# Two iterations behind instead of one: the theta step of a software-pipelined kernel moves, and gets a second PSUM bank

## The chip, the cores and the metric

The kernel runs on one core of a Trainium2 chip. The metric is device time in microseconds (us) for one execution. TensorE (PE in the profile) multiplies matrices into the eight banks of PSUM; its weight loads are listed apart as PEld. VectorE is DVE, ScalarE is ACT, GpSimd is POOL, and SyncE (SP) issues most DMAs. Each engine takes its instructions in the order in which they are written, and the engines meet at semaphores.

## The reference

Three layers run after one another on 2 batches of 768 tokens. An attention with a decaying state (8 heads of 64) gives x, 768 x 512 per batch. A mixing layer turns x by angles theta, mixes over tokens and applies a channel matrix. A gated layer follows. Cut to what matters here:

```python
state = gamma * state + einsum('bhd,bhe->bhde', k[:, :, t], v[:, :, t])
y[:, :, t] = scale * einsum('bhd,bhde->bhe', q[:, :, t], state)
...
theta = x @ w_theta
zr, zi = x * np.cos(theta), x * np.sin(theta)
y = einsum('ts,bsd->btd', w_tok_r, zr) + einsum('ts,bsd->btd', w_tok_i, zi)
u = x + y
x = u + np.maximum(u @ w_ch, 0.0)
...
h = gelu(x @ w_in); u, v = h[..., :512], h[..., 512:]
v_n = (v - mean(v)) / sqrt(var(v) + 1e-6) * g_ln
x = x + (u * (einsum('ts,bsd->btd', w_sg, v_n) + b_sg)) @ w_out
```

## The kernel before

The tokens are cut into 12 chunks of 128 (NCH = 12, six for each batch, CHUNKS = 6). The kernel has two parts.

The first part is a loop over the chunks, written for each engine apart. TensorE's iteration i issues, in this order: `scores(i)` (L349: scores of the chunk into banks 0 and 1), `delta(i)` (L364: what the chunk adds to the state, into bank 2; not for the last chunk of a batch), `x_rows(i - 1)` (L403: four transposes of the chunk before into bank 6), `carried(i)` (L380: the part of the output that comes from the state, into the pair of banks `ypair`; not for the first chunk of a batch), `theta(i - 1)` (L416: 12 matmuls of 512 columns, x and w_theta being split in two parts each, into bank 7), and `outputs(i)` (L390: the part that comes from the chunk itself, onto `ypair`).

ACT's iteration stores the finished output of a chunk (`store_x`, L547 as `xh` and L548 as `x`), stores the transposed rows (`xn`, L556), rounds theta to whole turns (`to_whole`, L562 and L564), and takes sine and cosine (L570, L579). DVE masks the scores (`mask`, L687, two halves as `am`), scales the state (L697), splits x (`split_x`, L678, which writes `xl`), takes the fraction of a turn (`fraction`, L718, which reads the theta bank) and its size (L725) and multiplies x by the sine (`zi`, L710). Between the two halves of `mask(i, ...)` on DVE stands `split_x(i - 1)`. In iteration 0 only, DVE also splits w_theta (L668). POOL scales q and k (L809, L821) and multiplies x by the cosine (`zr`, L828). `carried(i)` waits until ACT has stored the output of chunk i - 1, since `ypair` exists once; `x_rows(i - 1)` waits for the same store, and `theta(i - 1)` for `xl` of chunk i - 1 and for the fraction of chunk i - 2.

The second part is a row of wide phases (`wide`, L442): mix, ch, in_v, in_u, sg and out, for each batch. Mix takes 12 tiles (zr and zi of six chunks); a tile is split into two parts on ACT (L589) and DVE (L705) into a ring of five, and meets eight banks with three matmuls of 384 columns each. Token weights are split on ACT (L605) and POOL (L834). In iteration 12, in which there are no scores any more, the first four banks of the first mix tile (HEAD = 4) stand on TensorE ahead of `x_rows(11)` and `theta(11)`; after them come the other four, of which bank 7 is that of theta and waits for the last fraction.

Of the kernel before, what the change touches and what calls it, by code (L numbers as in the profile page):

```python
# [9 lines left out]
ACT = mybir.ActivationFunctionType  # L10
# [5 lines left out]
def build(nc, qT, kT, k, v, w_theta, w_tok_rT, w_tok_iT, w_ch, w_in, w_sgT, b_sg, w_out,  # L16
# [24 lines left out]
    with ctx:  # L41
# [89 lines left out]
        banks += [ctx.enter_context(nc.psum_tensor(f"bank{n}", [P, BANK], F32)) for n in range(6, 8)]  # L131
        bank_delta, bank_warm, bank_xn, bank_theta = banks[2], banks[3], banks[6], banks[7]

# [204 lines left out]
        def _(pe):  # L338
# [67 lines left out]
            def theta(i):  # L406
                pe.wait_ge(xh_ready, i + 1)
                pe.wait_ge(xl_ready, i + 1)
                if i == 0:
                    pe.wait_ge(wtheta_ready, DT)  # L410
                if i >= 1:
                    pe.wait_ge(frac_ready, i)
                for m in range(DT):
                    hi, lo = xh[:, i % 2, m * P:(m + 1) * P], xl[:, i % 2, m * P:(m + 1) * P]
                    for n, (a, w) in enumerate(((hi, wtheta_hi), (hi, wtheta_lo), (lo, wtheta_hi))):
                        mm = pe.matmul(bank_theta[:, :], a, w[:, m, :], start=(m == 0 and n == 0),  # L416
                                       stop=(m == DT - 1 and n == 2))
                mm.then_inc(theta_done, 1)

            def wide(p, begun=0, only=None):  # L420


# [28 lines left out]
                def wait_bank(n):  # L451
                    if n in p.before:
                        by, count = p.before[n]
                        pe.wait_ge(evac_sem[by], count)
                    elif n < 2:
                        pe.wait_ge(masked, 2 * NCH)
                    elif n == 2:
                        pe.wait_ge(state_ready, B * (CHUNKS - 1))
                    elif n in (4, 5):
                        pe.wait_ge(x_stored, NCH)  # L460
                        pe.wait_ge(xh_ready, NCH)
                    elif n == 6:
                        pe.wait_ge(xn_stored, NCH)
                    elif n == 7:
                        pe.wait_ge(frac_ready, NCH)

                if only:
                    wait_tile(0)
                    for n in range(only):
                        wait_bank(n)  # L470
                        part(0, n)
                    return
                for k in range(p.k - 2):
                    wait_tile(k)
                    for n in range(begun if k == 0 else 0, p.n_banks):
                        if k == 0:
# [22 lines left out]

            HEAD = 4  # L500
            for i in range(NCH + 1):
                if i < NCH:
                    scores(i)
                    if i % CHUNKS < CHUNKS - 1:
                        delta(i)
                else:
                    wide(phases[0], only=HEAD)
                if i >= 1:
                    x_rows(i - 1)
                if i < NCH:  # L510
                    carried(i)
                if i >= 1:
                    theta(i - 1)
                if i < NCH:
                    outputs(i)

            wide(phases[0], begun=HEAD)
            for p in phases[1:]:
                wide(p)
# [11 lines left out]
        def _(act):  # L531
# [26 lines left out]
            def to_whole(i):  # L558
                act.wait_ge(theta_done, i + 1)
                if i >= 1:  # L560
                    act.wait_ge(frac_ready, i)
                act.activation(whole[:, :], bank_theta[:, :], ACT.Copy, bias=ROUND, scale=INV_2PI).then_inc(rounded, 1)  # L562
                act.wait_ge(rounded, i + 1)
# [42 lines left out]

            for i in range(NCH + 1):
                if i >= 1:
                    store_x(i - 1)
                if i >= 2:  # L610
                    sine(i - 2)
                if i >= 1:
                    store_xn(i - 1)
                if i >= 2:
                    cosine(i - 2)
                if i >= 1:
                    to_whole(i - 1)
                if 3 <= i < 3 + PRE:
# [36 lines left out]
        def _(dve):  # L655
# [56 lines left out]
            def fraction(i):  # L712

                dve.wait_ge(whole_ready, i + 1)
                if i >= 2:
                    dve.wait_ge(sin_ready, i - 1)
                    dve.wait_ge(size_ready, i - 1)
                dve.scalar_tensor_tensor(frac[:, i % 2, :], bank_theta[:, :], INV_2PI, whole[:, :],  # L718
                                         ALU.mult, ALU.subtract).then_inc(frac_ready, 1)
# [7 lines left out]

            for i in range(NCH + 1):
                if i >= 2:
                    fraction(i - 2)  # L730
                if i < NCH:
                    mask(i, 0)
                if i >= 1:
                    split_x(i - 1)
# [4 lines left out]
                if i == 0:  # L739
                    split_wtheta()  # L740
                if i >= 2:
                    magnitude(i - 2)
                    imaginary(i - 2)
                if i == NCH - 1:
# [52 lines left out]
        def _(pool):  # L797
# [52 lines left out]
            scale_k(0)  # L850
            for i in range(NCH + 1):
                if i + 1 < NCH:
                    scale_q(i + 1)
                    scale_k(i + 1)
                if 3 <= i < 3 + PRE:
                    split_weight(i - 3)
                if i >= 2:
                    real(i - 2)
            for n in range(PRE, YDEAD):
# [53 lines left out]
```

## Time and profile before

| | |
|---|---|
| median of 3 runs | 388.15 us (387.07 to 388.25) |
| the profiled execution | 385.92 us, span of its instructions 384.2 us |
| TensorE matmuls busy | 369.8 us (96% of the span) |
| TensorE weight loads busy | 343.6 us (89%) |
| DVE, ACT, POOL busy | 186.9, 132.1, 112.7 us |
| mean granted clock of TensorE | 0.996 |

The times of the trace count from the first instruction of the span. Busy shares are means over both parts of the kernel; matmuls overlap each other and their ends are modelled, so where matmuls follow one another the distance from start to start tells more than the duration. In rows of the timeline the bracket at the end names how long the engine had been idle and what released it; where it says "issue", the profile shows no releaser.

### The profile page before, as it was taken

How to read it: one execution, taken by the hardware profiler on the slowest of the kernel's cores; microseconds unless marked ns; L12 is line 12 of the kernel's file. 1: busy time of each engine (PE TensorE's matmuls, PEld its weight loads, DVE VectorE, ACT ScalarE, POOL GpSimd, SP SyncE). 2: the span in 40 equal slices, each digit the busy share in tenths (PEclk: the TensorE clock that was granted, in tenths of full speed). 3: DMA queues.
4: the chain of work that ended last, by engine and by line, in shares of the span. 5: the costliest groups of instructions: out<-in, count | busy, mean ns of one | idle time of the engine just before them, and what ended most of it. 6: DMA issues, size and time to landing. Idle time of an engine off the chain costs nothing.

```text
span 384.2 us, 6030 instructions
## 1 busy us (share of the span) xinstructions
PE 369.8 (96%) x2490; PEld 343.6 (89%) x2490; DVE 186.9 (49%) x267; ACT 132.1 (34%) x213; POOL 112.7 (29%) x82
## 2 busy tenths in 40 slices
PE   6799899998999999999999999999999999999996
PEld 4577677777899999999999998899899999999996
DVE  3846866747579324211264642550461229167514
ACT  3266456557564211111222412437136211212100
POOL 4634885451589510000015330019115000000000
PEclk9899999999999999999999999999999999999999
DMA  8934544550044310000002230004100000000314
GB/s 287 389 117 164 155 123 135 183 201 6 23 142 138 112 55 2 0 2 0 2 0 86 66 124 2 0 0 138 55 2 0 0 2 0 3 1 2 123 43 164
DMA packets 15292, 29.21 MB, mean 76 GB/s; under 512 B 1824, under 2 KB 4000, under 8 KB 15264
## 3 DMA queue, kind: packets, MB, share of 16 engines
q1 hardware_dynamic: 14544, 27.92, 22.0%
q10 hardware_dynamic: 720, 0.89, 0.7%
q8 instruction: 20, 0.33, 0.4%
q14 instruction: 8, 0.07, 0.1%
HBM read 25.67 MB, written 3.15 MB: 75 GB/s over the span
## 4 chain that ended last, share of the span: by engine, by line
PE 86%; issue 4%; POOL 4%; DVE 3%; ACT 1%; DMA 1%; ACTq 0%; POOLq 0%; DVEq 0%
PE bank L442 53%; PE ypair L442 18%; PE bank L416 8%; PE ypair L390 2%; PE bank L349 2%; DVE wtheta_lo L668 1%; PE bank L403 1%; DMA table<-in_tables 1%; PE ypair L380 1%; PE bank L364 1%; POOL ks L821 1%; POOL zr L828 1%; POOL wtok L834 1%; POOL qs L809 1%; DVE xl L678 1%
## 5 line engine op out<-in xcount | busy, mean ns | idle before, releaser
L442 PE MATMUL bank<-wtok,ring 128*128 128x384 f32 x432 | 79.5, 335 | 0.6 <-DVE frac L718 0.5
L442 PEld LDWEIGHTS bank<-wtok,ring 128*128 128x128 f32 x432 | 75.0, 188 | 1.7 <-DVE frac L718 0.8
L442 PE MATMUL bank<-wsg_hi,ring 128*128 128x384 f32 x144 | 38.3, 334 | 0.0
L834 POOL TENSOR_TENSOR win_lo<-stage,win_hi 128x512 fp32r<-128x512 f32 x8 | 13.2, 1660 | 74.6 <-ACT win_hi L605 74.6
L705 DVE TENSOR_TENSOR ring<-x,ring 128x768 fp32r<-128x768 f32 x16 | 18.4, 1154 | 31.3 <-ACT ring L589 31.3
L589 ACT ACTIVATE ring<-x 128x768 fp32r<-128x768 f32 x16 | 13.5, 846 | 46.3 <-PE bank L442 46.3
L834 POOL TENSOR_TENSOR wtok<-stage,wtok 128x768 fp32r<-128x768 f32 x12 | 25.6, 2161 | 10.2 <-ACT wtok L605 10.2
L442 PE MATMUL ypair<-wtok,ring 128*128 128x384 f32 x144 | 28.5, 334 | 0.0
L705 DVE TENSOR_TENSOR ring<-zi,ring 128x512 fp32r<-128x512 f32 x12 | 16.2, 1369 | 22.7 <-ACT ring L589 22.7
L442 PEld LDWEIGHTS bank<-wsg_hi,ring 128*128 128x128 f32 x144 | 26.2, 188 | 0.0
L442 PEld LDWEIGHTS ypair<-wtok,ring 128*128 128x128 f32 x144 | 25.3, 188 | 0.1
L828 POOL TENSOR_TENSOR zr<-xn,cos 128x512 f32<-128x512 f32 x12 | 17.0, 1417 | 25.3 <-ACT cos L579 25.3
L442 PE MATMUL bank<-ring,wch_hi 128*128 128x384 f32 x96 | 24.4, 334 | 0.0
L442 PE MATMUL bank<-ring,win_hi 128*128 128x384 f32 x96 | 24.4, 334 | 0.0
L442 PE MATMUL bank<-ring,wout_hi 128*128 128x384 f32 x96 | 24.3, 334 | 0.0
L416 PE MATMUL bank<-wtheta_hi,xh 128*128 128x512 f32 x48 | 19.8, 413 | 4.5 <-DVE xl L678 2.7
L442 PE MATMUL bank<-wsg_lo,ring 128*128 128x384 f32 x72 | 24.0, 334 | 0.0
L705 DVE TENSOR_TENSOR ring<-zr,ring 128x512 fp32r<-128x512 f32 x12 | 15.2, 1293 | 16.0 <-ACT ring L589 15.9
L718 DVE SCALAR_TENSOR_TENSOR frac<-bank,whole 128x512 f32<-128x512 f32 x12 | 8.3, 692 | 29.1 <-ACT whole L564 29.1
L809 POOL TENSOR_TENSOR qs<-q_in,qdec 128x512 f32<-128x512 f32 x12 | 16.6, 1383 | 14.9 <-PE ypair L390 9.4
L442 PE MATMUL bank<-win_hi,ring 128*128 128x512 f32 x64 | 20.7, 390 | 0.0
L705 DVE TENSOR_TENSOR ring<-vg,ring 128x512 fp32r<-128x512 f32 x12 | 8.0, 690 | 24.1 <-ACT ring L589 24.1
(108 smaller groups left out, 755.0 us busy)
## 6 DMA issues: line engine op xcount, KB each, us to landing
q_in<-in_qT SPq DMA_DIRECT2D x12, 256.0 KB, 3.5
kT_in<-in_kT SPq DMA_DIRECT2D x12, 256.0 KB, 4.2
outT<-x SPq DMA_DIRECT2D x16, 192.0 KB, 1.8
k_in<-in_k SPq DMA_DIRECT2D x11, 256.0 KB, 4.5
v_in<-in_v SPq DMA_DIRECT2D x11, 256.0 KB, 2.7
stage<-in_w_tok_rT SPq DMA_DIRECT2D x6, 384.0 KB, 5.2
stage<-in_w_tok_iT SPq DMA_DIRECT2D x6, 384.0 KB, 3.0
stage<-in_w_sgT SPq DMA_DIRECT2D x6, 384.0 KB, 2.9
```

Of the source, the lines that this page charges most:

```text
L349: mm = pe.matmul(banks[r][:, p * P:(p + 1) * P], kT_in[rs, slot, p * P:(p + 1) * P], qs[rs, i % 2, p, :], start=True, stop=True)
L364: mm = pe.matmul(bank_delta[r * HD:(r + 1) * HD, p * HD:(p + 1) * HD], ks[:, i % 2, h * HD:(h + 1) * HD], v_in[:, i % IN_SLOTS, h * HD:(h ...
L380: pe.matmul(ypair[o * HD:(o + 1) * HD, r, j * P:(j + 1) * P], st[rs, (i - 1) % CHUNKS % 2, p, :], qs[rs, i % 2, p, :], start=(j == 0), sto ...
L390: mm = pe.matmul(ypair[o * HD:(o + 1) * HD, r, j * P:(j + 1) * P], v_in[:, slot, h * HD:(h + 1) * HD], am[:, i % 2, r, 2 * j + o, :], star ...
L416: mm = pe.matmul(bank_theta[:, :], a, w[:, m, :], start=(m == 0 and n == 0), stop=(m == DT - 1 and n == 2))
L442: mm = pe.matmul(banks[n][:, 0:cols], still[a], move[w], start=(k == 0 and j == 0), stop=(k == p.k - 1 and j == 2))
L589: act.activation(ring[:, r % RING, 0, 0:src.shape[1]], src, ACT.Copy).then_inc(split_hi, 1)
L705: dve.tensor_tensor(ring[:, r % RING, 1, 0:n], src, ring[:, r % RING, 0, 0:n], ALU.subtract).then_inc(split_lo, 1)
L718: dve.scalar_tensor_tensor(frac[:, i % 2, :], bank_theta[:, :], INV_2PI, whole[:, :], ALU.mult, ALU.subtract).then_inc(frac_ready, 1)
L809: pool.tensor_tensor(qs[:, i % 2, :, :], q_in[:, slot, :].rearrange("p (m t) -> p m t", m=PAIRS), qdec[:, :, :], ALU.mult).then_inc(q_read ...
L828: pool.tensor_tensor(zr[:, i, :], xn[:, i % 2, :], cos[:, i % 2, :], ALU.mult).then_inc(zr_ready, 1)
L834: pool.tensor_tensor(lo, stage[:, (n + DT) % STAGE, 0:src.shape[1]], hi, ALU.subtract).then_inc(w_ready, 1)
```

## The change

TensorE's loop gets one iteration more (NCH + 2), and in iteration i it issues `x_rows(i - 2)` and `theta(i - 2)` in place of those of i - 1. The steps on ACT, DVE and POOL that follow from theta move by one iteration likewise: sine, cosine, `to_whole`, the store of the rows, `fraction`, `magnitude`, `imaginary` and `real`. The store of x and `split_x` stay one iteration behind the scores. Theta alternates between bank 7 and bank 3, which served only the warm-up; `theta(i)` so waits for the fraction of chunk i - 2, not i - 1. The four banks of wide work in iteration 12 are gone: the first mix tile is issued whole, behind the last theta, and its bank 3 waits for a fraction as well.

```diff
-        bank_delta, bank_warm, bank_xn, bank_theta = banks[2], banks[3], banks[6], banks[7]
+        bank_delta, bank_warm, bank_xn = banks[2], banks[3], banks[6]
+        bank_theta = [banks[3], banks[7]]
...
-                if i >= 1:
-                    pe.wait_ge(frac_ready, i)
+                if i >= 2:
+                    pe.wait_ge(frac_ready, i - 1)
...
+                    elif n == 3:
+                        pe.wait_ge(frac_ready, NCH - 1)
...
-            HEAD = 4
-            for i in range(NCH + 1):
+            for i in range(NCH + 2):
                 if i < NCH:
                     scores(i)
                     if i % CHUNKS < CHUNKS - 1:
                         delta(i)
-                else:
-                    wide(phases[0], only=HEAD)
-                if i >= 1:
-                    x_rows(i - 1)
+                if i >= 2:
+                    x_rows(i - 2)
                 if i < NCH:
                     carried(i)
-                if i >= 1:
-                    theta(i - 1)
+                if i >= 2:
+                    theta(i - 2)
                 if i < NCH:
                     outputs(i)
...
-            for i in range(NCH + 1):
-                if i >= 1:
+            for i in range(NCH + 2):
+                if 1 <= i <= NCH:
                     store_x(i - 1)
-                if i >= 2:
-                    sine(i - 2)
-                if i >= 1:
-                    store_xn(i - 1)
-                if i >= 2:
-                    cosine(i - 2)
-                if i >= 1:
-                    to_whole(i - 1)
+                if i >= 3:
+                    sine(i - 3)
+                if i >= 2:
+                    store_xn(i - 2)
+                if i >= 3:
+                    cosine(i - 3)
+                if i >= 2:
+                    to_whole(i - 2)
...
-            for i in range(NCH + 1):
-                if i >= 2:
-                    fraction(i - 2)
+            for i in range(NCH + 2):
+                if i >= 3:
+                    fraction(i - 3)
                 if i < NCH:
                     mask(i, 0)
-                if i >= 1:
+                if 1 <= i <= NCH:
                     split_x(i - 1)
```

On TensorE at the start of the loop, before, iteration 1 runs from the scores of chunk 1 over the transposes (L403) and theta (L416) of chunk 0 to its outputs (L390):

```order
L349 MATMUL bank<-qs,kT_in 128x128 x8
L364 MATMUL bank<-v_in,ks 64x64 x8
L403 MATMUL bank<-ident,x 128x128 x4
L380 MATMUL ypair<-qs,st 64x128 x8
L416 MATMUL bank<-wtheta_hi,xh 128x512
L416 MATMUL bank<-wtheta_lo,xh 128x512
L416 MATMUL bank<-wtheta_hi,xl 128x512
...
L390 MATMUL ypair<-am,v_in 64x128 x8
```

In the change, from the outputs of chunk 1 on, on the same engine (L391 is `outputs(1)`, L350 and L365 belong to chunk 2, L404 and L417 to chunk 0):

```order
L391 MATMUL ypair<-am,v_in 64x128 x8
L350 MATMUL bank<-qs,kT_in 128x128 x8
L365 MATMUL bank<-v_in,ks 64x64 x8
L404 MATMUL bank<-ident,x 128x128 x4
L381 MATMUL ypair<-qs,st 64x128 x8
L417 MATMUL bank<-wtheta_hi,xh 128x512
L417 MATMUL bank<-wtheta_lo,xh 128x512
L417 MATMUL bank<-wtheta_hi,xl 128x512
```

The first theta has moved behind the outputs of chunk 1 and behind the scores, delta and carried part of chunk 2.

At the end of the loop, before, TensorE goes from `outputs(11)` (L390) to 12 wide matmuls (L442), then to the transposes and theta of chunk 11, then to the rest of the wide work:

```order
L390 MATMUL ypair<-am,v_in 64x128 x8
L442 MATMUL bank<-wtok,ring 128x384 x12
L403 MATMUL bank<-ident,x 128x128 x4
L416 MATMUL bank<-wtheta_hi,xh 128x512
...
L442 MATMUL ypair<-wtok,ring 128x384 x6
```

In the change the left-out rows below hold the rest of theta(10) and all of `x_rows(11)` and `theta(11)`:

```order
L391 MATMUL ypair<-am,v_in 64x128 x8
L404 MATMUL bank<-ident,x 128x128 x4
L417 MATMUL bank<-wtheta_hi,xh 128x512
...
L442 MATMUL bank<-wtok,ring 128x384 x12
L442 MATMUL ypair<-wtok,ring 128x384 x6
```

Two thetas with their transposes now stand between the last outputs and the wide work, and no wide matmul stands ahead of them.

## Rows read from the trace of the kernel before

**Rows 1.** Busy time in the middle of the loop (columns: length, engines, PEclk, DMA).

```profile
core 0: us, PE busy (x) PEld busy (x) DVE busy (x) ACT busy (x) POOL busy (x), PEclk, DMA share, GB/s
50.00:94.00 44.00, 41.08 (x464) 32.02 (x460) 27.87 (x43) 26.09 (x46) 21.79 (x18) 1.00 0.43 139
```

**Rows 2.** Timeline, start of the loop: start us, duration us, instruction, idle before.

```profile
9.07 1.01 PE L364 MATMUL bank<-v_in,ks 128*64 128x64 f32 x16 [1.77 <-POOL ks L821]
...
10.46 5.49 DVE L668 TENSOR_TENSOR wtheta_lo<-stage,wtheta_hi 128x512 fp32r<-128x512 f32 x4
...
14.39 0.66 PE L403 MATMUL bank<-ident,x 128*128 128x128 f32 x4
...
17.32 0.68 DVE L687 TENSOR_TENSOR am<-bank,cmask 128x512 f32<-128x512 f32 x1
...
17.50 0.47 PE L416 MATMUL bank<-wtheta_hi,xh 128*128 128x512 f32 x1 [1.85 <-DVE xl L678]
...
20.43 1.09 PE L390 MATMUL ypair<-am,v_in 128*64 128x128 f32 x16
```

**Rows 3.** Timeline, iteration 2, a regular one.

```profile
21.45 1.16 PE L349 MATMUL bank<-qs,kT_in 64*128 64x128 f32 x16
22.55 0.69 PE L364 MATMUL bank<-v_in,ks 128*64 128x64 f32 x16
23.16 0.66 PE L403 MATMUL bank<-ident,x 128*128 128x128 f32 x4
...
23.27 1.24 DVE L678 TENSOR_TENSOR xl<-x,xh 128x512 fp32r<-128x512 f32 x1
...
23.75 0.67 PE L380 MATMUL ypair<-qs,st 64*64 64x128 f32 x16
...
24.61 0.47 PE L416 MATMUL bank<-wtheta_hi,xh 128*128 128x512 f32 x1 [0.20 <-issue]
```

**Rows 4.** Timeline of TensorE, iterations 4, 5, 6 and 11.

```profile
35.68 1.16 PE L349 MATMUL bank<-qs,kT_in 64*128 64x128 f32 x16
...
39.31 0.47 PE L416 MATMUL bank<-wtheta_hi,xh 128*128 128x512 f32 x1 [0.27 <-issue]
...
43.25 1.16 PE L349 MATMUL bank<-qs,kT_in 64*128 64x128 f32 x16
45.35 0.66 PE L403 MATMUL bank<-ident,x 128*128 128x128 f32 x4 [0.94 <-ACT x L548]
...
46.86 0.47 PE L416 MATMUL bank<-wtheta_hi,xh 128*128 128x512 f32 x1 [0.26 <-issue]
...
50.82 1.16 PE L349 MATMUL bank<-qs,kT_in 64*128 64x128 f32 x16
...
54.08 0.47 PE L416 MATMUL bank<-wtheta_hi,xh 128*128 128x512 f32 x1 [0.89 <-DVE xl L678]
...
86.43 1.16 PE L349 MATMUL bank<-qs,kT_in 64*128 64x128 f32 x16
...
88.83 0.66 PE L403 MATMUL bank<-ident,x 128*128 128x128 f32 x4 [1.24 <-ACT x L548]
...
90.02 0.50 PE L416 MATMUL bank<-wtheta_hi,xh 128*128 128x512 f32 x1
```

**Rows 5.** Timeline of TensorE's weight loads, end of the loop.

```profile
94.00 2.04 PEld L442 LDWEIGHTS bank<-wtok,ring 128*128 128x128 f32 x12 [0.17 <-issue]
...
99.17 1.12 PEld L442 LDWEIGHTS ypair<-wtok,ring 128*128 128x128 f32 x6
...
101.63 2.56 PEld L442 LDWEIGHTS bank<-wtok,ring 128*128 128x128 f32 x15 [0.81 <-DVE frac L718]
...
111.14 2.04 PEld L442 LDWEIGHTS bank<-wtok,ring 128*128 128x128 f32 x12 [0.43 <-DVE ring L705]
```

**Rows 6.** Busy time and granted clock in stretches of the start, columns as in rows 1.

```profile
9.27:12.67 3.40, 2.87 (x34) 2.46 (x32) 2.61 (x4) 1.95 (x4) 2.12 (x2) 0.50 1.06 387
...
16.08:19.49 3.41, 1.99 (x9) 1.68 (x10) 2.25 (x4) 0.00 (x0) 0.77 (x1) 1.00 0.98 367
```

More of the change, by code:

```diff
@@ L415, in theta, with wide @@
                     for n, (a, w) in enumerate(((hi, wtheta_hi), (hi, wtheta_lo), (lo, wtheta_hi))):
-                        mm = pe.matmul(bank_theta[:, :], a, w[:, m, :], start=(m == 0 and n == 0),
+                        mm = pe.matmul(bank_theta[i % 2][:, :], a, w[:, m, :], start=(m == 0 and n == 0),
                                        stop=(m == DT - 1 and n == 2))
                 mm.then_inc(theta_done, 1)
-            def wide(p, begun=0, only=None):
+            def wide(p):
                 def part(k, n):
@@ L465, in wait_bank @@
                         pe.wait_ge(frac_ready, NCH)
[L467 to L472, printed above, removed]
                 for k in range(p.k - 2):
                     wait_tile(k)
-                    for n in range(begun if k == 0 else 0, p.n_banks):
+                    for n in range(p.n_banks):
                         if k == 0:
@@ L505, in _ @@
                         delta(i)
-                else:
-                    wide(phases[0], only=HEAD)
-                if i >= 1:
-                    x_rows(i - 1)
+                if i >= 2:
+                    x_rows(i - 2)
                 if i < NCH:
                     carried(i)
-                if i >= 1:
-                    theta(i - 1)
+                if i >= 2:
+                    theta(i - 2)
                 if i < NCH:
                     outputs(i)
-            wide(phases[0], begun=HEAD)
-            for p in phases[1:]:
+            for p in phases:
                 wide(p)
@@ L561, in to_whole @@
                     act.wait_ge(frac_ready, i)
-                act.activation(whole[:, :], bank_theta[:, :], ACT.Copy, bias=ROUND, scale=INV_2PI).then_inc(rounded, 1)
+                act.activation(whole[:, :], bank_theta[i % 2][:, :], ACT.Copy, bias=ROUND, scale=INV_2PI).then_inc(rounded, 1)
                 act.wait_ge(rounded, i + 1)
@@ L717, in fraction @@
                     dve.wait_ge(size_ready, i - 1)
-                dve.scalar_tensor_tensor(frac[:, i % 2, :], bank_theta[:, :], INV_2PI, whole[:, :],
+                dve.scalar_tensor_tensor(frac[:, i % 2, :], bank_theta[i % 2][:, :], INV_2PI, whole[:, :],
                                          ALU.mult, ALU.subtract).then_inc(frac_ready, 1)
@@ L740, in _ @@
                     split_wtheta()
-                if i >= 2:
-                    magnitude(i - 2)
-                    imaginary(i - 2)
+                if i >= 3:
+                    magnitude(i - 3)
+                    imaginary(i - 3)
                 if i == NCH - 1:
@@ L850, in _ @@
             scale_k(0)
-            for i in range(NCH + 1):
+            for i in range(NCH + 2):
                 if i + 1 < NCH:
@@ L856, in _ @@
                     split_weight(i - 3)
-                if i >= 2:
-                    real(i - 2)
+                if i >= 3:
+                    real(i - 3)
             for n in range(PRE, YDEAD):
```

## The prediction, made before the changed kernel ran

> **What bounds the kernel now.** I read the busy time by stage first. In the middle of the loop TensorE is busy for 41.08 of 44 us, while DVE has 27.87, ACT 26.09 and POOL 21.79 [rows 1]. So TensorE is the bound of the loop, and no other engine has less than 16 us of room. What can be won there is the time in which TensorE stands still inside an iteration. The wide part after the loop is not touched by the change, but for its first tile.
>
> Then I read one regular iteration in the timeline [rows 3]. From start to start, scores to delta takes 22.55 - 21.45 = 1.10 us, delta to the transposes 0.61, transposes to the carried part 0.59, and the carried part to theta 0.86. The last one is too long. In iteration 11, where nothing is waited for, transposes, carried part and theta follow in 90.02 - 88.83 = 1.19 us [rows 4], which leaves 1.19 - 0.59 = 0.60 for the last step. The missing 0.26 is a wait that the row calls "issue": the split of x (`xl`) ends at 23.27 + 1.24 = 24.51 and theta starts at 24.61 [rows 3]. Theta uses an `xl` that was made in the same iteration, and just misses it.
>
> Four iterations are longer. In 4, 5 and 11 ACT has weights or ring tiles to split, so the store of x comes late, and the transposes and then theta wait; in 6 theta waits 0.89 us for `xl` [rows 4].
>
> Last I read both ends. At the start theta stands at 17.50 after 1.85 us of idling, because DVE splits w_theta from 10.46 to 15.95 before it can mask chunk 1 [rows 2]. At the end, the wide matmuls wait 0.81 us for the last fraction and 0.43 us for a split tile [rows 5].
>
> **The change part by part.** No matmul is added or removed, and no DMA. Every step keeps its price; only waits go or come.
>
> The loop. In the change, `theta(i - 2)` and `x_rows(i - 2)` find their inputs made in the iteration before, so both waits go. What stays is the wait of `carried(i)` for the store of x of chunk i - 1, as `ypair` exists once; the transposes now stand before that wait and cover 0.59 us of it. From scores to theta a full iteration then takes 1.10 + 0.61 + 0.59 + 0.60 = 2.90 us, against 24.61 - 21.45 = 3.16. Iterations 2, 3, 7, 8, 9 and 10 are of this kind: 6 x 0.26 = 1.56 us. Iteration 4 took 39.31 - 35.68 = 3.63 and falls to 2.90: 0.73 us (0.32 at the transposes, the rest at theta). In iteration 5, x is stored for a start at 45.35 in any case [rows 4]; the scores end their 1.10 at 44.35 and the transposes 0.59 later at 44.94, so the carried part starts at 45.35 and theta at 45.95 instead of 46.86: 0.91. Iteration 6 has no carried part: 54.08 - 50.82 = 3.26 becomes 1.10 + 0.61 + 0.59 = 2.30: 0.96. In iteration 11 the carried part starts at 88.83 and theta at 89.43 instead of 90.02: 0.59. The sum is 1.56 + 0.73 + 0.91 + 0.96 + 0.59 = 4.75 us. If only the idle times that the rows name are taken (6 x 0.20 in the regular iterations; 0.32 + 0.27; 0.94 + 0.26; 0.89; 1.24; less what comes back at the carried part, 0.41 in iteration 5 and 0.65 in 11) it is 4.1, which is my lower bound.
>
> The start. Here the change loses. The outputs of chunk 1 no longer wait behind theta, but behind the second half of the mask, which ends at 17.32 + 0.68 = 18.00; with the 0.1 us that such a hand-over takes (24.51 to 24.61) they start at 18.1 instead of 20.43 [rows 2, 3]. That is 2.3 us earlier, but with the transposes (0.59) and theta (20.43 - 17.50 = 2.93) of chunk 0 undone, 3.5 us of work. The stage is 1.2 us behind. The idling grows: the carried part starts at 14.39 in place of the transposes and ends 0.60 later, so TensorE stands still from 15.0 to 18.1, some 3.1 us, against 1.85.
>
> The clock. The granted clock was 0.50, TensorE's lower level of 1.2 GHz, from 9.27 to 12.67, a stretch of 3.40 us [rows 6]. Before it fell, the engine had run the scores of chunk 0 and stood idle for 1.77 us [rows 2]; before it rose, it had been at work for 2.87 us of the stretch. The later gap, of 1.85 us, was followed by theta, and the clock of 16.08 to 19.49 is 1.00 [rows 6]. So a gap of this size can cost the clock or not, and in the change the later gap grows to 3.1 us, longer than either, with outputs and scores behind it in place of theta. I count one more low stretch of 3.4 us, at about 19.5. All of it would be filled with work at half speed, so it costs 3.4 / 2 = 1.7 us. The bounds are 0 and 1.7.
>
> The Trainium skill, TensorE: Matmul & The Clock Gate, Part 1 (the HAM clock gate), tells that the clock is halved by idleness and given back by activity, and its section on HAM oscillation reckons the penalty as throttled time times (1 - 1.2/2.4). With the 3.40 us of the row this is an estimate of 1.7 us, and it speaks against a change that lengthens an early gap.
>
> The end. Before, from the first wide weight load to the load of tile 3 it is 111.14 - 94.00 = 17.1 us [rows 5]. In that time stand 12 + 60 = 72 wide matmuls, each 2.04 / 12 = 0.17, so 12.2 us, and one theta with transposes. In the change there stand two thetas with transposes, 2 x (0.59 + 2.93) = 7.0, and the same 72: 19.3 us, of which 3.5 are the work that was left over at the start. So 15.8 against 17.1: 1.3 us won, if no wait is left. It can be so. The fraction of chunk 11 frees bank 7 at 101.63, 2.46 us after theta's last weight load ended at 99.17; in the change seven banks of three matmuls, 3.6 us, stand ahead of bank 7. Tile 3 was ready 111.14 - 99.17 = 12.0 us after theta, and starts at 12.2 in the change: just covered. The bounds are 0.8 (frac wait alone) and 1.7 (theta is shorter here: 99.17 - 96.04 = 3.13 us with its transposes).
>
> Moved work on ACT, DVE and POOL costs nothing: each keeps its place behind the same TensorE step, and the 16 us of room [rows 1] hide it. If that cover failed, the masks would be late next, and the outputs behind them. The second theta bank costs nothing either: with theta two behind, its reuse wait is met long before.
>
> Sum: 4.75 + 1.3 - 1.2 = 4.85 us won without the clock, 4.85 - 1.7 = 3.1 with it. Against the profiled execution (385.92 us, span 384.2) that is 382.8 us, span 381.1. The median of the runs shown is 388.15, 2.2 us above the profiled one; I put the same gain on it: **385.1 us**.
>
> **The rivals.**
>
> *The clock stays up.* If the early gap costs no clock, all of 4.85 us is won: 383.3 us. For it: the gap of 1.85 us kept the clock, and there is work from 18.1 on. Against it: the gap of 1.77 us lost it, and this one is longer than both [rows 2]. Chance 0.30.
>
> *A new wait at the end takes the gain.* With two thetas in a row and no wide work between, the second might wait for a bank or a rounding: one chain from theta's end to the free bank, 2.46 us [rows 5]. With the low clock 3.1 - 2.46 = 0.6 us would be left: 387.5 us, no change. The condition is that ACT and DVE don't finish the fraction of chunk 9 within outputs, transposes, theta and transposes (1.0 + 0.59 + 2.93 + 0.59 = 5.1 us) after theta(9). 5.1 against 2.46 speaks against it. Chance 0.10.
>
> *Slower: the clock goes down and stays down.* Each low stretch of 3.4 us costs 1.7. It decides from the third one on: 3 x 1.7 = 5.1 is more than 4.85. With four it is 388.15 - 4.85 + 6.8 = 390.1 us. Against it: the one low stretch in the trace ended while the engine was at work [rows 6], and after the gap TensorE has work without a pause. Chance 0.08.
>
> My forecast, with one low stretch: chance 0.52.
>
> **How the numbers follow.** About 0.3%, 1.2 us, is what a measurement of this kernel can tell from no change. The forecast (385.1) and the first rival (383.3) are faster, 0.82 together, of which I take 0.02 off for a small gain that the runs can't tell. The second rival is the same with 0.10, and with that 0.12; slower has 0.08. The forecast's own range comes from its bounds: loop 4.1 to 4.75, end 0.8 to 1.7, so 384.7 to 386.2. The range for 8 in 10 reaches from the first rival's best (4.75 + 1.7 - 1.2 = 5.25, 382.9) to the second rival's 387.5.
>
> **What would show it.** In the profile after: theta should follow the carried part by 0.60 us in all iterations, with no wait for `xl`; the transposes should not wait for the store of x, while the carried part still does in iterations 5 and 11 (0.4 to 0.7 us); the idle time before the outputs of chunk 1 should be near 3.1 us; the granted clock should show a second low stretch near 19.5 us; and the wide matmuls should run without a wait from the first tile to tile 3. The prediction is wrong if the regular iterations stay at 7.1 us (another engine bounds them), if the wide work starts with a wait, or if more than one further low stretch appears.

## The result and the profile after

The changed kernel takes 382.49 us (median of 4 runs, 380.43 to 384.61), against 387.69 us for the kernel before in the same series (median of 4, 387.07 to 388.25). The ratio is 0.9867 with a 95% interval of 0.9822 to 0.9912. The forecast of 385.1 us had the direction, but only 3.1 us of the 5.2 that were won, and its range ended at 382.9, 0.4 us above the result.

The profiled execution took 380.43 us, its span 378.7 us: 5.5 us less than before. First the timeline of the changed kernel at the start (start us, duration us, instruction, idle time before it and what ended it):

```profile
14.33 0.67 PE L381 MATMUL ypair<-qs,st 64*64 64x128 f32 x16
...
18.01 1.09 PE L391 MATMUL ypair<-am,v_in 128*64 128x128 f32 x16 [3.01 <-DVE am L679]
...
19.03 1.16 PE L350 MATMUL bank<-qs,kT_in 64*128 64x128 f32 x16
...
20.12 0.69 PE L365 MATMUL bank<-v_in,ks 128*64 128x64 f32 x16
...
20.74 0.66 PE L404 MATMUL bank<-ident,x 128*128 128x128 f32 x4
...
21.32 0.67 PE L381 MATMUL ypair<-qs,st 64*64 64x128 f32 x16
...
21.92 0.50 PE L417 MATMUL bank<-wtheta_hi,xh 128*128 128x512 f32 x1
```

The outputs of chunk 1 (L391) start at 18.01, behind the mask and after 3.01 us of idling, as worked out (18.1 and 3.1). In iteration 2 theta (L417) follows the carried part (L381) by 0.60 us and waits for nothing; before it was 0.86 [rows 3]. The next rows are from iterations 5 and 11 of the changed kernel, where the carried part waits for the store of x:

```profile
41.71 0.67 PE L381 MATMUL ypair<-qs,st 64*64 64x128 f32 x16 [0.35 <-ACT x L540]
...
82.23 0.67 PE L381 MATMUL ypair<-qs,st 64*64 64x128 f32 x16 [0.65 <-ACT x L540]
```

Before, the transposes waited 0.94 and 1.24 us at these places [rows 4]; the transposes now cover 0.59 us of it. Over the loop, from 18 to 87 us, grouped by line (busy us and mean ns; idle us before), no wait stands ahead of theta and the transposes any more:

```profile
L417 PE MATMUL bank<-wtheta_hi,xh 128*128 128x512 f32 x40 | 16.7, 417 | 0.0
...
L391 PE MATMUL ypair<-am,v_in 128*64 128x128 f32 x176 | 12.0, 279 | 3.0 <-DVE am L679 3.0
...
L404 PE MATMUL bank<-ident,x 128*128 128x128 f32 x42 | 7.0, 287 | 0.0
L381 PE MATMUL ypair<-qs,st 64*64 64x128 f32 x144 | 6.0, 282 | 1.0 <-ACT x L540 1.0
```

And the weight loads of the changed kernel at the end of the loop, in the timeline:

```profile
86.80 0.42 PEld L404 LDWEIGHTS bank<-ident,x 128*128 128x128 f32 x4 [0.17 <-issue]
...
89.83 0.58 PEld L404 LDWEIGHTS bank<-ident,x 128*128 128x128 f32 x4
...
93.04 2.17 PEld L442 LDWEIGHTS bank<-wtok,ring 128*128 128x128 f32 x12
...
96.24 3.13 PEld L442 LDWEIGHTS bank<-wtok,ring 128*128 128x128 f32 x18
...
104.56 3.13 PEld L442 LDWEIGHTS bank<-wtok,ring 128*128 128x128 f32 x18
```

The two last thetas stand at 86.80 and 89.83, the wide work starts at 93.04, and none of the waits of [rows 5] is left. Tile 3 begins behind 6 of the 18 loads of the last row, at 104.56 + 1.04 = 105.6.

From these rows the 5.5 us of the two profiled executions divide as follows.

| stage | before | after | won | forecast |
|---|---|---|---|---|
| start: outputs of chunk 1 begin, with 3.52 us of work moved | 20.43 | 18.01 + 3.52 | -1.1 | -1.2 |
| loop: scores of chunk 2 to the end of the outputs of chunk 11 | 94.00 - 21.45 | 86.80 - 19.03 | 4.8 | 4.75 |
| end: from there to tile 3, less the moved work | 111.14 - 94.00 | 105.6 - 86.80 - 3.52 | 1.9 | 1.3 |
| clock: a further low stretch | none | none | 0 | -1.7 |

Three terms came out within 0.6 us. The clock term did not show in this pair of profiles. But the 4 runs of the change differ by 4.2 us, and their mean granted clock goes with their time:

```
380.43 us  0.995
382.17 us  0.991
382.81 us  0.987
384.61 us  0.982
```

In the profiled run the clock is low from 9.7 to 13.1 us and at 1.00 before and after. A stretch of 3.4 us at half clock takes 0.0045 off the mean over 379 us, so by this estimate 0.995 is one low stretch, 0.991 two or one of twice the length, and 0.982 four. The profile of before had one too [rows 6].

So the experiments ask two things: is the clock term there after all, and is each of the other terms what it was held to be.

### The profile page after: what moved, and what is told of

It reads as the page before. It is cut to its first block, busy times and chain, and to the rows that moved or that the text cites. A ratio compares the mean times of both kernels' runs of the same rounds, so it can differ in the third digit from the quotient of the medians.

```text
span 378.7 us, 6029 instructions
## 1 busy us (share of the span) xinstructions
PE 367.9 (97%) x2490; PEld 343.7 (91%) x2490; DVE 185.8 (49%) x267; ACT 131.8 (35%) x213; POOL 114.4 (30%) x82
## 4 chain that ended last, share of the span: by engine, by line
PE 90%; issue 3%; POOL 2%; DVE 2%; DMA 1%; ACT 1%; ACTq 0%; POOLq 0%
PE bank L442 55%; PE ypair L442 19%; PE bank L417 8%; PE ypair L391 2%; PE bank L350 2%; PE bank L404 1%; PE bank L365 1%; DMA table<-in_tables 1%; PE ypair L381 1%; DVE wtheta_lo L660 1%; POOL ks L813 1%; POOL qs L801 1%; POOL zr L820 0%; DVE am L679 0%; POOL cmask L840 0%
## 5 line engine op out<-in xcount | busy, mean ns | idle before, releaser
L442 PE MATMUL bank<-wtok,ring 128*128 128x384 f32 x432 | 78.6, 334 | 0.0
L442 PEld LDWEIGHTS bank<-wtok,ring 128*128 128x128 f32 x432 | 75.3, 188 | 0.1
L442 PE MATMUL bank<-wsg_hi,ring 128*128 128x384 f32 x144 | 38.3, 334 | 0.0
L697 DVE TENSOR_TENSOR ring<-x,ring 128x768 fp32r<-128x768 f32 x16 | 16.7, 1048 | 31.3 <-ACT ring L581 31.3
L442 PE MATMUL ypair<-wtok,ring 128*128 128x384 f32 x144 | 28.5, 334 | 0.0
L442 PEld LDWEIGHTS bank<-wsg_hi,ring 128*128 128x128 f32 x144 | 26.1, 188 | 0.0
L442 PEld LDWEIGHTS ypair<-wtok,ring 128*128 128x128 f32 x144 | 25.3, 188 | 0.0
L442 PE MATMUL bank<-ring,win_hi 128*128 128x384 f32 x96 | 24.4, 334 | 0.0
L442 PE MATMUL bank<-ring,wch_hi 128*128 128x384 f32 x96 | 24.3, 334 | 0.0
L442 PE MATMUL bank<-ring,wout_hi 128*128 128x384 f32 x96 | 24.3, 334 | 0.0
L442 PE MATMUL bank<-wsg_lo,ring 128*128 128x384 f32 x72 | 24.0, 334 | 0.0
L442 PE MATMUL bank<-win_hi,ring 128*128 128x512 f32 x64 | 20.7, 390 | 0.0
L417 PE MATMUL bank<-wtheta_hi,xh 128*128 128x512 f32 x48 | 20.0, 416 | 0.0
L417 PE MATMUL bank<-wtheta_lo,xh 128*128 128x512 f32 x48 | 18.8, 392 | 0.0
```

What stands on the lines that cost most here:

```text
L417: mm = pe.matmul(bank_theta[i % 2][:, :], a, w[:, m, :], start=(m == 0 and n == 0), stop=(m == DT - 1 and n == 2))
L442: mm = pe.matmul(banks[n][:, 0:cols], still[a], move[w], start=(k == 0 and j == 0), stop=(k == p.k - 1 and j == 2))
L697: dve.tensor_tensor(ring[:, r % RING, 1, 0:n], src, ring[:, r % RING, 0, 0:n], ALU.subtract).then_inc(split_lo, 1)
```

## The experiments

Two theories. **A**: the early gap lets the clock fall in some executions, and each fall costs up to 1.7 us; the schedule alone is worth about 5.5 us. **B**: the spread has another cause.

**The change again**, nothing edited.

> The changed kernel itself, for the spread of its runs. Theory A (the early gap of 3.0 us makes the clock fall in some executions, and each fall costs up to 1.7 us): several of the runs lie 1.5 to 4 us above the fastest, and these have a lower mean granted clock (0.991 or less against 0.995). Theory B (the spread has another cause): time and granted clock don't go together.

Measured: 382.53 us (median of 6, 380.96 to 382.63). One run had a clock of 0.995 (381.26 us), the other five 0.991 or less. The fastest, 380.96 us, is one of these five, so time and clock go together, but not strictly. The profiled one, of 382.61 us, shows the fall. Three rows of its timeline, then stretches of 1 us of the same execution (columns as in rows 1; PEclk is the third number from the end):

```profile
18.60 1.60 PE L391 MATMUL ypair<-am,v_in 128*64 128x128 f32 x16 [4.29 <-DVE am L679]
20.14 2.08 PE L350 MATMUL bank<-qs,kT_in 64*128 64x128 f32 x16
...
24.07 0.50 PE L417 MATMUL bank<-wtheta_hi,xh 128*128 128x512 f32 x1
```

```profile
17.00:18.00 1.00, 0.00 (x0) 0.00 (x0) 1.00 (x3) 0.00 (x0) 0.00 (x0) 1.00 1.00 360
18.00:19.00 1.00, 0.40 (x8) 0.43 (x10) 0.79 (x2) 0.00 (x0) 0.00 (x0) 1.00 1.00 385
19.00:20.00 1.00, 1.00 (x14) 0.81 (x9) 0.00 (x0) 0.00 (x0) 0.00 (x0) 0.52 0.42 145
20.00:21.00 1.00, 1.00 (x10) 0.86 (x10) 0.00 (x0) 0.76 (x2) 0.65 (x1) 0.50 0.02 6
21.00:22.00 1.00, 1.00 (x12) 0.92 (x10) 0.00 (x0) 0.33 (x1) 1.00 (x2) 0.50 0.74 195
22.00:23.00 1.00, 1.00 (x20) 0.79 (x18) 0.73 (x2) 0.00 (x0) 0.62 (x1) 0.77 0.80 307
```

After the gap the granted clock is 0.5, the level of 1.2 GHz, from about 19.0 to 22.5, and the scores of chunk 2 take 2.08 us for 1.16. This is the low stretch that the prediction set at 19.5 us. By the mean clock the second low stretch, or as much low time, comes in 8 of 10 executions of the change, though not in the one that was profiled first; where it lies is read for this one alone.

From the outputs of chunk 1 to theta of chunk 0 it is 24.07 - 18.60 = 5.47 us here, and 21.92 - 18.01 = 3.91 in the execution profiled first: this low stretch costs 1.56 us. The two executions are 2.18 us apart, and the other 0.59 us is not the clock. The outputs start that much later, behind a gap of 4.29 us and not 3.01, because DVE's split of w_theta took longer. First the rows of this execution, then those of the one profiled first:

```profile
10.27 1.26 POOL L801 TENSOR_TENSOR qs<-q_in,qdec 128x512 f32<-128x512 f32 x1 [1.52 <-DMA q_in<-in_qT]
10.31 6.35 DVE L660 TENSOR_TENSOR wtheta_lo<-stage,wtheta_hi 128x512 fp32r<-128x512 f32 x4
```

```profile
10.33 5.48 DVE L660 TENSOR_TENSOR wtheta_lo<-stage,wtheta_hi 128x512 fp32r<-128x512 f32 x4
10.56 1.57 POOL L801 TENSOR_TENSOR qs<-q_in,qdec 128x512 f32<-128x512 f32 x1 [1.40 <-DMA q_in<-in_qT]
```

A tile of the split that starts before POOL scales q takes 0.68 us; those that start while POOL is scaling take 1.5 to 1.8. So theory B is right in part: the spread has a second source, the length of this split.

**The gap filled** with matmuls that serve nothing (their bank is free until theta of chunk 1):

```diff
                 if i < NCH:
                     carried(i)
+                if i == 1:
+                    pe.wait_ge(wtheta_hi_ready, DT)
+                    for n in range(12):
+                        pe.matmul(bank_theta[1][:, :], wtheta_hi[:, 0, 0:P], wtheta_hi[:, 0, :], start=True, stop=True)
                 if i >= 2:
                     theta(i - 2)
```

> The change, with 12 matmuls of 512 columns that serve nothing in the gap before the outputs of chunk 1, after the carried part; the rest stands as it was. Theory A: the gap closes to under 0.5 us, the schedule is otherwise the same, the clock no longer falls there, and the median comes down to within 0.5 us of the fastest run of the change (380.4 us), with a granted clock of 0.995 in nearly all runs. Theory B: the median and the spread stay as in the change (about 382.5 us).

Measured: 380.41 us (median of 6, 379.99 to 380.76), clock 0.994 to 1.0 in all six. The rows of the profile:

```profile
15.33 3.04 PE L508 MATMUL bank<-wtheta_hi 128*128 128x512 f32 x12
18.29 1.09 PE L391 MATMUL ypair<-am,v_in 128*64 128x128 f32 x16
```

TensorE does useless work for 3 us, the outputs start no sooner than in the change (18.29 against 18.01), and the median falls by 2.1 us. Theory A holds in the main: filling the gap is worth 2.1 us by the medians, and of this the rows above give the clock 1.56, besides the 1.1 us that the table has for the start. Where the rest lies is not shown; in this profile the split took 4.40 us.

**The gap taken away**, by splitting half of w_theta later on DVE:

```diff
-            def split_wtheta():
-                for n in range(DT):
+            def split_wtheta(part):
+                for n in range(2 * part, 2 * part + 2):
...
-                if i == 0:
-                    split_wtheta()
+                if i <= 1:
+                    split_wtheta(i)
```

> The change, with the split of w_theta on DVE cut in two: two tiles in iteration 0, two in iteration 1, behind the mask and the state of chunk 1. The outputs of chunk 1 then wait for the mask of about 15 us and not 18 us. Both theories: the gap of 3.0 us shrinks to under 1 us, and theta of chunk 0 finds its weights at about 18 us, so the profiled span falls by about 2.5 us. Theory A adds that the median lies within 0.5 us of the fastest run, so it falls by about 4 us against the change; by theory B it falls by 2.5.

Measured: 378.48 us (median of 6), 4.05 us less than the change, as theory A had it. The runs go from 377.96 to 380.8. The highest is the profiled one, with a clock of 0.991: the outputs of chunk 1 now wait 0.53 us and not 3.01 (at the full clock, in a later run, 1.19), but that execution was at the low level around them, as their 1.97 us against 1.09 shows:

```profile
16.41 1.97 PE L391 MATMUL ypair<-am,v_in 128*64 128x128 f32 x16 [0.53 <-DVE am L679]
```

**Before, its gap filled**, with 7 such matmuls ahead of theta of chunk 0.

```diff
+                if i == 1:
+                    pe.wait_ge(wtheta_hi_ready, DT)
+                    for n in range(7):
+                        pe.matmul(bank_theta[:, :], wtheta_hi[:, 0, 0:P], wtheta_hi[:, 0, :], start=True, stop=True)
                 if i >= 1:
                     theta(i - 1)
```

> The kernel before, with 7 matmuls of 512 columns that serve nothing in its gap of 1.85 us before theta of chunk 0. Theory A, if the smaller gap costs the clock too in some executions: the median of before (387.7 us) comes down to near its profiled execution (385.9 us). If only the longer gap costs the clock, or by theory B: no change within 0.5 us.

Measured: 385.95 us (median of 12, 385.27 to 387.01) against 386.88 us (median of 17, 384.82 to 388.12), ratio 0.9988 (0.9967 to 1.0008): not to be told from no change. But the 12 filled runs fall into two groups: the six with a clock of 0.999 or 1.0 take 385.27 to 385.56 us, the six with 0.991 to 0.996 take 386.34 to 387.01. The profiled one belongs to the second; its clock is low from 9.5 to 16.4 us, before the filled gap. The 17 runs of before say more: six have a clock of 0.991 or less, at 386.95 to 388.12 us, and eleven one of 0.996 or more, with a median of 385.68, though three of these took 386.88 to 387.03. So the kernel before loses the clock for this longer time too, only less often than the change, where it was 8 of 10 runs.

**Before once more**, nothing edited, to see it.

> The kernel before once more, for its granted clock in another execution. Theory A: if the run is near 387 us or above, the profile shows a second low stretch near 13 to 20 us, or its mean clock is 0.991 or less; if it is near 385.5, only one or none. Theory B: one low stretch whatever the time.

Measured: 386.92 us, mean clock 0.991. Stretches of this execution, then theta of chunk 0 and the outputs of chunk 1 in its timeline:

```profile
13.00:14.00 1.00, 0.82 (x16) 0.77 (x16) 1.00 (x2) 0.00 (x0) 1.00 (x2) 0.71 1.07 393
14.00:15.00 1.00, 1.00 (x8) 0.72 (x4) 1.00 (x1) 0.00 (x0) 1.00 (x2) 0.50 1.03 394
...
19.00:20.00 1.00, 1.00 (x3) 0.74 (x3) 0.00 (x0) 0.00 (x0) 0.00 (x0) 0.50 0.17 59
20.00:21.00 1.00, 1.00 (x5) 0.86 (x4) 0.00 (x0) 0.00 (x0) 0.00 (x0) 0.88 0.04 14
```

```profile
16.90 0.77 PE L416 MATMUL bank<-wtheta_hi,xh 128*128 128x512 f32 x1 [0.65 <-issue]
...
21.37 1.09 PE L390 MATMUL ypair<-am,v_in 128*64 128x128 f32 x16
```

The low level holds from 13 to 20 us, while in the execution of [rows 6] it held from 9.27 to 12.67. Theta of chunk 0 takes 21.37 - 16.90 = 4.47 us, against 2.93 at the full clock [rows 2]. So the low clock costs before 1.54 us here, the price that it has in the change; the execution is only 1.0 us longer than the profiled one, as its split of w_theta began 0.58 us sooner (9.88 against 10.46). The same program falls at other places in other executions.

**Both kernels with all early gaps filled**: besides the gap of chunk 1, two matmuls of the warm-up's kind behind the scores of chunk 0 and six of 512 columns behind its outputs. The edit of the change (in before the bank is `bank_theta`):

```diff
                     scores(i)
+                    if i == 0:
+                        for n in range(2):
+                            pe.matmul(bank_warm[:, 0:WARM_COLS], cos[:, 0, 0:P], cos[:, 0, 0:WARM_COLS], start=True, stop=True)
...
                     outputs(i)
+                if i == 0:
+                    pe.wait_ge(wtheta_hi_ready, 1)
+                    for n in range(6):
+                        pe.matmul(bank_theta[1][:, :], wtheta_hi[:, 0, 0:P], wtheta_hi[:, 0, :], start=True, stop=True)
```

> The kernel before with all three early gaps filled by matmuls that serve nothing, so that the granted clock has no reason to fall. Theory A (the schedule alone is worth 5.5 us, and the clock costs both kernels something in some of their runs): 5.5 us slower than the change filled in the same way, at about 385.5 us, with a spread under 1 us. Theory B (the clock costs the change alone): the median of before as it was, 386.5 to 387.5.

> The change with all three early gaps filled. Theory A: 380.0 to 380.5 us with a spread under 1 us, as with one gap filled, 5.5 us faster than before filled in the same way. Theory B: 4 us or less between the two.

Measured: before 385.7 us (12 runs, 385.35 to 386.3), the change 380.24 us (6 runs, 380.0 to 380.7), the profiled clock 1.0 in both. With the clock out of the way the two stand 5.46 us apart, and each varies by less than 1 us. The split of w_theta is alike too, 5.52 us in both profiles. Theory A again: this is what the schedule alone is worth. But filling did not make before faster in this series, where the plain kernel took 385.69 us (median of 17), and six plain runs with a clock of 1.0 took 384.45 to 385.48. A filled kernel varies less; it is not the fastest that a kernel runs.

The next three kernels ran in another series than the gap-filled change with which they are compared. Before took 386.48 us there and 386.88 in the series of the gap-filled change, so differences of some 0.4 us between them mean nothing.

**Wide work put back between the last thetas** (three banks; on the gap-filled change).

```diff
+                if i == NCH + 1:
+                    wide(phases[0], only=3)
                 if i >= 2:
                     x_rows(i - 2)
...
-            for p in phases:
+            wide(phases[0], begun=3)
+            for p in phases[1:]:
                 wide(p)
```

> The gap-filled change, with the first three banks of the first mix tile (9 wide matmuls) put back ahead of the transposes and theta of chunk 11. Theory A (what counts at the end is how early the last theta ends, since tile 3 is ready 12.0 us after it): theta ends 1.5 us later, tile 3 then waits about 1.3 us, and the kernel is about 1.3 us slower than the gap-filled change (380.4 us). Theory B (the end gains since theta and wide work no longer alternate, or by nothing that the order of this work decides): no change within 0.4 us.

Measured: 382.81 us (median of 4, 381.16 to 383.09). In the profiled execution (381.16 us) the waits of before are back:

```profile
96.84 2.58 PEld L442 LDWEIGHTS bank<-wtok,ring 128*128 128x128 f32 x15 [0.29 <-DVE frac L723]
...
101.82 2.04 PEld L442 LDWEIGHTS bank<-wtok,ring 128*128 128x128 f32 x12 [0.31 <-DVE ring L710]
...
106.37 2.06 PEld L442 LDWEIGHTS bank<-wtok,ring 128*128 128x128 f32 x12 [0.43 <-DVE ring L710]
```

They are 1.03 us together, near the 1.3 that were expected: what counts at the end is when the last theta is done. The median is 2.4 us above the gap-filled change, 1.4 more than these waits. The profiled run is the only one of the four with a clock of 1.0; the runs of the gap-filled change at 1.0 took 379.99 to 380.76 us, median 380.17, which is 1.0 less. The other three runs, 382.64 to 383.09 us, had 0.996, which is one low stretch by the estimate above. Its place was not profiled, and that it is the whole 1.4 us stays open.

**One bank for theta** (on the gap-filled change).

```diff
-        bank_theta = [banks[3], banks[7]]
+        bank_theta = [banks[7], banks[7]]
...
-                if i >= 2:
-                    pe.wait_ge(frac_ready, i - 1)
+                if i >= 1:
+                    pe.wait_ge(frac_ready, i)
```

> The gap-filled change with theta in bank 7 alone, each theta waiting for the fraction of the chunk before. Theory A: in the loop nothing waits, since that fraction is made at the start of the iteration and theta stands at its end; at the end theta of chunk 11 waits for the fraction of chunk 10, 2.46 us less the transposes, about 1.9 us, and the kernel is 1.9 us slower than the gap-filled change (380.4 us). Theory B: the second bank is worth something in every iteration, 2 us or more over the loop besides the end, so 4 us or more.

Measured: 382.82 us (median of 4, 382.64 to 384.34), 2.4 us above the gap-filled change. The weight loads of the last two thetas, then their first matmuls:

```profile
87.44 0.19 PEld L417 LDWEIGHTS bank<-wtheta_hi,xh 128*128 128x128 f32 x1 [0.76 <-ACT xh L543]
...
92.61 0.19 PEld L417 LDWEIGHTS bank<-wtheta_hi,xh 128*128 128x128 f32 x1 [1.94 <-issue]
```

```profile
87.47 0.47 PE L417 MATMUL bank<-wtheta_hi,xh 128*128 128x512 f32 x1 [0.55 <-DVE frac L714]
...
92.65 0.47 PE L417 MATMUL bank<-wtheta_hi,xh 128*128 128x512 f32 x1 [1.73 <-DVE frac L714]
```

The wait of 1.94 us before theta of chunk 11 is the one expected (1.9). A second one, 0.76 us before theta of chunk 10, was missed: with no scores in iteration 12 it stands only one set of transposes behind `outputs(11)`, too early for the fraction of chunk 9. (The row of the weight load names another store that ended about then; the rows of the matmuls name the fraction.) The second bank pays at the end alone, where two thetas follow each other: from the scores of chunk 2 to the end of `outputs(11)` both kernels take 67.8 us. At the end it is worth 2.4 us by the medians, 2.7 by the two waits.

**The transposes behind the carried part** (on the gap-filled change).

```diff
-                if i >= 2:
-                    x_rows(i - 2)
                 if i < NCH:
                     carried(i)
+                if i >= 2:
+                    x_rows(i - 2)
```

> The gap-filled change, with the transposes behind the carried part and not ahead of it. Theory A (the transposes give the store of x its cover): the carried part waits 0.59 us more in iterations 5 and 11 and about 0.35 us in iteration 4, nothing in the others; 1.5 us slower than the gap-filled change (380.4 us). Theory B (being two behind is enough, the place does not count): no change within 0.4 us.

Measured: 380.26 us, no change (380.41). Here theory A, as I had put it, fell in its sum though not in its waits. The timeline of iteration 5 and of a regular one, the eighth:

```profile
42.19 0.67 PE L381 MATMUL ypair<-qs,st 64*64 64x128 f32 x16 [0.94 <-ACT x L544]
...
54.92 0.67 PE L381 MATMUL ypair<-qs,st 64*64 64x128 f32 x16
55.52 0.66 PE L404 MATMUL bank<-ident,x 128*128 128x128 f32 x4
55.94 0.48 PE L417 MATMUL bank<-wtheta_hi,xh 128*128 128x512 f32 x1
...
58.86 1.09 PE L391 MATMUL ypair<-am,v_in 128*64 128x128 f32 x16
...
65.53 1.09 PE L391 MATMUL ypair<-am,v_in 128*64 128x128 f32 x16
```

The carried part waits 0.94 us in iteration 5 (0.35 with the transposes ahead), 1.24 in 11 and 0.32 in 4: the cover is lost as expected, 1.5 us. But a regular iteration takes 65.53 - 58.86 = 6.67 us, where the change takes 6.86. Theta follows the transposes by 0.42 us, and the transposes the carried part by 0.60; in the change the steps are 0.60 (carried part to theta) and 0.58 (transposes to carried part). One step is 0.18 us shorter, in the nine iterations that have a carried part and transposes, and that pays the 1.5 back.

This profile also parts the clock from the split. Its split took 6.35 us and its outputs of chunk 1 start at 18.64, as in the change run again (6.35 and 18.60). But most of its gap is filled, 1.35 us being left, its clock is 1.00 from 13 us on, and it takes 380.91 us against 382.61. Its loop is 0.17 us shorter by the order, so some 1.5 us is left for the clock.

**The best of these together.** First the halved split with the two earlier gaps filled, that of chunk 1 being left open:

> The change with the split of w_theta cut in two, and with matmuls that serve nothing in the two earlier gaps too: 2 of the warm-up's kind behind the scores of chunk 0, 6 of 512 columns behind its outputs. Theory A: the clock stays up in all runs, the spread is under 1 us, and the median is that of the fastest runs of the halved split, about 378.0 us (378.5 was its median). If the matmuls come in the way of scores or delta, it is up to 1.2 us slower. Theory B: median and spread of the halved split (377.96 to 380.8).

Measured: 378.15 us (378.13 to 378.44): 0.3 us below the median of the halved split, without its spread. Then, on top of it, the transposes ahead of the carried part only where the store of x is late:

```diff
+                late_store = i in (4, 5, NCH - 1)
+                if i >= 2 and late_store:
+                    x_rows(i - 2)
                 if i < NCH:
                     carried(i)
-                if i >= 2:
+                if i >= 2 and not late_store:
                     x_rows(i - 2)
```

> The halved split with all early gaps filled (378.15 us), and with the transposes ahead of the carried part only in iterations 4, 5 and 11, where the store of x is late, and behind it elsewhere. Theory A (a regular iteration is 0.19 us shorter where the transposes stand next to theta, 6.67 against 6.86 us, and the cover for the store counts in three iterations only): iterations 2, 3, 7, 8, 9 and 10 win 0.19 us each, 1.1 us in all, 377.0 us. Theory B (the 0.19 us came from something else): 378.15 within 0.3.

Measured: 377.15 us (median of 5, 377.09 to 377.41), ratio to before 0.9766 (0.9734 to 0.9797), the fastest kernel of the study. The 1.0 us won is the six regular iterations at 0.19 us: in the two profiles, from the scores of chunk 2 to the start of `outputs(11)`, it is 65.58 us against 66.76.

## Why the prediction was wrong

*Loop, 4.75 us*: right. The profiles give 4.8, the waits that were named are the ones that went, and those that were to stay (0.41 and 0.65 us at the carried part) are there with 0.35 and 0.65.

*Start, -1.2 us*: right for the profiled execution; -1.1, with the idle time at 3.01 us. The term goes with the split of w_theta: where that took 6.35 us, the outputs stood 0.59 us later.

*End, 1.3 us*: the mechanism was right, as the run with wide work between the thetas shows, but the term was mis-sized: it is 1.9. I had priced each of the two last thetas with its transposes at the loop's 0.59 + 2.93 = 3.52 us; from 86.80 to 93.04 they take 3.1 each, 0.8 us less together, while the wide work up to tile 3 took 12.6 us and not 12.2. The profile before had the price: 3.13 us stood in my upper bound of 1.7, for one of the two thetas, and I did not take it for both.

*Clock, -1.7 us*: this is the step that failed, and in the sum, not in the mechanism. The fall exists, at the place and at about the price forecast: 1.56 us in the profile of the change run again. The Trainium skill, TensorE: Matmul & The Clock Gate, HAM oscillation, reckons the penalty as throttled time times (1 - 1.2/2.4). With the 3.40 us of [rows 6] that is an estimate of 1.7 us, and the 1.56 us of the trace is near it. The error was where I put the charge. I took 1.7 us off the gain between two executions, one of which (the profiled execution of before, 385.92 us) had no second low stretch, and then put that gain on the median of before's runs, 388.15 us. That median lay 2.2 us above the profiled execution, and I did not ask why. At least part of it is the same loss: before run again, at 386.92 us, has theta of chunk 0 in a low stretch, for 1.54 us. So the loss was charged to the change, on top of a start that already held it. By medians of filled and unfilled kernels, filling is worth 382.5 - 380.2 = 2.3 us in the change, and in before from nothing to 2.0 (385.69 to 387.69 in four series, against 385.7 filled). In the series of the result the two losses nearly cancel, and the 5.5 us of the schedule come through as 5.2; in the second series, where before lost 1.2, it is 4.35. The clocks of the first runs of before are not on record, so that their 2 us are all clock is argued and not shown; the split of w_theta can be part of it.

*The range.* A gain of 5.2 us lies just inside the 5.25 that its best end had. The time came out below 382.9 also because the median of before was 388.15 us when the range was worked out and 387.69 with a fourth run. The forecast's own range should have begun at 384.6 and not 384.7 (4.75 + 1.7 - 1.2 - 1.7 = 3.55 off 388.15).

*The rivals.* "The clock stays up" (383.3 us) came nearest in number, but for the wrong reason: the clock did not stay up in the median run, before's fell as well. "A new wait at the end" did not come, and the run with one bank shows what it would have cost, 2.4 us. "The clock goes down and stays down" has a hint in the single run of 384.61 us at 0.982, four low stretches by the estimate above, which was not profiled.

## What to carry to other kernels

Before a gain worked out from one profile is put on a median, ask what makes the median differ from the profiled execution (here the clock, and a step on DVE whose length varied), and whether the change's own losses are already in it; a few runs with their clocks, or a pair of kernels with the gaps filled by useless matmuls, tell that apart. A stretch without work for TensorE near the start can cost twice, once as idle time and once as half-speed work after it, and it pays to move what the gap waits for, here half of a split that was needed only later. Lag two steps behind and a second bank cost nothing in the loop, but look at the two ends: there the lag is paid (3.5 us of work left over) or needs the bank.

## What was unexpected of the hardware

The granted clock of one program falls at other places in other executions: in before from 9.27 to 12.67 us in one and from 13 to 20 us in another. Its times go from 384.45 to 388.25 us. With all early gaps filled, the clock is 1.0 in the profile and the times stay within 1 us.

The length of one DVE step hangs on when POOL starts. The split of w_theta took 4.40, 5.48 or 6.35 us in different executions, as two, three or all four of its tiles started while POOL was scaling q or k, at 1.5 to 1.8 us a tile against 0.68.

The step from one kind of matmul to the next has its own price. Theta (128 rows by 128 columns of weights) follows the transposes, which have the same shape, after 0.42 us, but follows the carried part (64 by 64) after 0.60, and the transposes follow or precede the carried part at 0.60 and 0.58. Putting the two steps of equal shape next to each other is worth 0.19 us an iteration, and was found only since the order was changed for another reason. The last two thetas, which follow their transposes directly, have it too (3.1 us against 3.52). That the shape is the cause is not shown; no run changes the shape alone.
